# Attention inputs r and k loaded as 96 rows instead of 128, and pair products of the second layer moved to one engine

**Trace summary.** The page is one execution under the profiler, slowest core; times in us unless marked ns, Lnnn a source line. Parts: engine busy times, 40 slices in busy tenths (PEclk is TensorE's granted clock), DMA queues, the critical chain, the costliest instruction groups (busy, mean ns, idle before and its releaser), DMA issues.

```text
span 273.2 us, 12959 instructions
## 1 busy us (share of the span) xinstructions
PE 252.5 (92%) x5427; PEld 196.8 (72%) x5427; DVE 158.8 (58%) x345; ACT 137.7 (50%) x334; POOL 128.4 (47%) x144
## 2 busy tenths in 40 slices
PE   5966699999999999989999998979999899999995
PEld 4655588888888888865565564545555599999994
DVE  2354557897878879684335244399862974334420
ACT  4455548888877888755422231311011855545541
POOL 3754446786868768630979794167530000000000
PEclk9999979999999999999999999999999999999999
DMA  6946629999999999969989999300000022222222
GB/s 213 383 141 201 218 63 303 336 314 396 373 349 384 349 354 347 375 213 388 337 252 390 385 416 407 117 0 0 2 0 1 0 89 88 86 87 88 86 86 86
DMA packets 28490, 59.44 MB, mean 218 GB/s; under 512 B 2480, under 2 KB 21552, under 8 KB 28464
## 3 DMA queue, kind: packets, MB, share of 16 engines
q1 hardware_dynamic: 28464, 59.11, 60.6%
HBM read 54.38 MB, written 4.72 MB: 216 GB/s over the span
## 4 chain that ended last, share of the span: by engine, by line
PE 80%; issue 5%; DVE 5%; POOL 4%; ACT 4%; DMA 1%; POOLq 0%; DVEq 0%; ACTq 0%
PE bank L1059 21%; PE xp L1059 17%; PE cum L1059 16%; PE sc L1059 11%; PE bank L1135 5%; POOL kk L516 4%; PE bank L1172 3%; ACT e_neg L596 2%; PE bank L1301 2%; PE xp L1104 2%; PE xp L1301 1%; DMA w_in<-in_w_dram 1%; PE sc L1336 1%; DVE qq L989 1%; DVE qq L985 1%
## 5 line engine op out<-in xcount | busy, mean ns | idle before, releaser
L516 POOL TENSOR_TENSOR kk<-rk_in,e_neg 128x512 f32<-128x512 f32 x24 | 28.3, 1181 | 33.9 <-ACT e_neg L596 33.9
L1059 PE MATMUL bank<-g_hi,c_hi 128*128 128x384 f32 x96 | 32.2, 335 | 0.8 <-DVE g_lo L1019 0.8
L1059 PE MATMUL bank<-g_lo,c_hi 128*128 128x384 f32 x96 | 32.1, 334 | 0.0
L1059 PE MATMUL bank<-g_hi,c_lo 128*128 128x384 f32 x96 | 32.1, 334 | 0.0
L522 POOL TENSOR_TENSOR rkT<-rk_in 128x512 f32<-128x512 f32 x24 | 30.7, 1279 | 0.0
L560 POOL TENSOR_TENSOR cc<-c_row 128x512 f32<-128x512 f32 x24 | 27.5, 1145 | 5.1 <-PE bank L1301 4.0
L782 ACT ACTIVATE o_sb<-bank,row_scale 128x384 f32<-128x384 f32 x24 | 14.0, 582 | 27.5 <-PE bank L1059 27.5
L578 POOL TENSOR_TENSOR q<-bT,aT 128x512 f32<-128x512 f32 (+1 forms) x12 | 16.6, 1385 | 18.2 <-DVE qq L989 9.2
L1035 DVE TENSOR_TENSOR c_lo<-ccT_a,c_hi 128x512 fp32r<-128x512 f32 x18 | 12.5, 692 | 20.5 <-ACT c_hi L770 20.3
L529 POOL TENSOR_TENSOR z<-v_in,bon 128x384 f32<-128x384 f32 x24 | 20.0, 834 | 8.1 <-issue 5.6
L596 ACT ACTIVATE e_neg<-cum 128x520 f32<-128x520 f32 x24 | 14.5, 603 | 14.2 <-PE cum L1059 14.2
(11 more groups left out here) (193 smaller groups left out, 596.4 us busy)
## 6 DMA issues: line engine op xcount, KB each, us to landing
rk_in<-in_rk_dram SPq DMA_DIRECT2D x24, 512.0 KB, 5.1
w_early<-in_moe_w_dram SPq DMA_DIRECT2D x12, 512.0 KB, 5.9
w_early<-in_moe_w_dram SPq DMA_DIRECT2D x8, 768.0 KB, 7.5
w_late<-in_moe_w_dram SPq DMA_DIRECT2D x4, 1536.0 KB, 10.0
w_early<-in_moe_w_dram SPq DMA_DIRECT2D x4, 1536.0 KB, 8.9
w_in<-in_w_dram SPq DMA_DIRECT2D x24, 192.0 KB, 4.3
v_in<-in_v_dram SPq DMA_DIRECT2D x24, 192.0 KB, 5.2
out_dram<-o_sb SPq DMA_DIRECT2D x24, 192.0 KB, 1.9
```

What stands on the lines that cost most here:

```text
L516: g.tensor_tensor(by_chunk(kk[:, n % 2]), by_chunk(rk_in[:, n % RKB, 1]), dec, ALU.mult).then_inc(kk_done, 1)
L1059: return t_.matmul(o, lhsT, rhs, start=start, stop=stop, skip_group_check=True)
```

**Old kernel.**

| | before |
|---|---|
| device time, median of 3 | 275.98 us (275.5 to 278.36) |
| the profiled execution's own time | 274.91 us |
| its span in the trace | 273.2 us |
| PE busy | 252.5 us (92%) |
| DVE busy | 158.8 us (58%) |
| ACT busy | 137.7 us (50%) |
| POOL busy | 128.4 us (47%) |
| granted TensorE clock, mean | 0.993 |
| chain that ended last | PE 80%, issue 5%, DVE 5%, POOL 4%, ACT 4%, DMA 1% |
| `rk_in` loads | 24, 512 KB each, 5.1 us from issue to landing |
| all DMA | 59.44 MB, mean 218 GB/s |

**Reference program.**

```python
for t in range(S):                                   # attention, state 48 x 48 per head
    y[:, :, t] = r_t @ (state + (u * k_t) outer v_t)
    state = w_t[..., None] * state + k_t outer v_t
x = y as (3072, 384)
logits = x @ phi                                     # phi (384, 32): 8 experts x 4 slots
d = softmax of logits over tokens;  c = softmax over slots
slot_input = d.T @ x
slot_out[e] = relu(slot_input[e] @ w1[e]) @ w2[e]    # w1 (384, 1024), w2 (1024, 384)
x = c @ slot_out
out = ((x @ w_a) * (x @ w_b)) @ w_out                # 384 -> 1536 -> 384
```

**Modification.** The channels of r and k lie on the partitions as 16 groups of three and one row of zeros per head, where before 48 channels were followed by 16 rows of zeros. The first four tiles are loaded whole, zeros included; the later 20 come in three transfers, each of every fourth row (32 rows, 128 KB), and leave the zeros of the ring in place. `lnw` and `u` follow the same order. The mirrored products of the second layer are made by DVE instead of POOL.

```diff
+    DG = 3
+        def n_load_rk(n):
+            return 1 + n // RKB * DG
...
-                sp.dma_start(rk_in[:, n % RKB].rearrange("p i a t -> p (i a t)"), rk[n]).then_inc(load_rk[n % RKB], 16)
+                if n < RKB:
+                    sp.dma_start(rk_in[:, n % RKB].rearrange("p i a t -> p (i a t)"), rk[n]).then_inc(load_rk[n % RKB], 16)
+                else:
+                    for j in range(DG):
+                        sp.dma_start(rk_in[j::DG + 1, n % RKB].rearrange("p i a t -> p (i a t)"),
+                                     rk[n, j::DG + 1]).then_inc(load_rk[n % RKB], 16)
...
-            g.memset(lnw[:, :, :, D:DP], 0.0).then_inc(pool_const, 1)
+            g.memset(lnw.rearrange("p b h (i j) -> p (b h i) j", j=DG + 1)[:, :, DG:], 0.0).then_inc(pool_const, 1)
...
-                pool.wait_ge(load_rk[n % RKB], 16 * n_load(n, RKB))
+                pool.wait_ge(load_rk[n % RKB], 16 * n_load_rk(n))
...
-            for t in range(F2 // P):
-                if t == 0:
-                    pool.wait_ge(aT_done, 1)
-                    pool.wait_ge(bT_done, 1)
-                if t == 4:
-                    pool.wait_ge(bT_done, 2)
-                if t >= 2:
-                    pool.wait_ge(q_done, t - 1)
-                d = FIRST_D if t == 0 else 1
-                g.tensor_tensor(q2[:, t % 2, (d - 1) * NS:].rearrange("p (d i) -> p d i", i=NS), slots_of(bT, t, ND + 1 - d),
-                                shifted(aT, t, d, ND + 1 - d), ALU.mult).then_inc(q2_done, 1)
...
-                s.activation(lnw[:, n % 2, :, 0:D], w_in[:, n % 2], ACT.Ln).then_inc(lnw_done, 1)
+                s.activation(lnw[:, n % 2].rearrange("p h (i j) -> p (h i) j", j=DG + 1)[:, :, 0:DG],
+                             w_in[:, n % 2].rearrange("p h (i j) -> p (h i) j", j=DG), ACT.Ln).then_inc(lnw_done, 1)
...
+            def multiply_mirrored(t, d0=1, d1=ND + 1):
+                return ve.tensor_tensor(q2[:, t % 2, (d0 - 1) * NS:(d1 - 1) * NS].rearrange("p (d i) -> p d i", i=NS),
+                                        slots_of(bT, t, d1 - d0), shifted(aT, t, d0, d1 - d0), ALU.mult)
...
-            multiply_pairs(0, 0, FIRST_D)
-            link(ve.tensor_tensor(q2[:, 0, 0:(FIRST_D - 1) * NS].rearrange("p (d i) -> p d i", i=NS), slots_of(bT, 0, FIRST_D - 1),
-                                  shifted(aT, 0, 1, FIRST_D - 1), ALU.mult))
+            multiply_pairs(0, 0, FIRST_D).then_inc(q1_done, 1)
+            multiply_mirrored(0, 1, FIRST_D).then_inc(q2_done, 1)
+            dve.wait_ge(q1_done, 1)
+            dve.wait_ge(q2_done, 1)
             add_pairs(0, 1, FIRST_D).then_inc(q_begun, 1)
             multiply_pairs(0, FIRST_D, ND + 1).then_inc(q1_done, 1)
-            dve.wait_ge(q1_done, 1)
-            dve.wait_ge(q2_done, 1)
+            multiply_mirrored(0, FIRST_D, ND + 1).then_inc(q2_done, 1)
+            dve.wait_ge(q1_done, 2)
+            dve.wait_ge(q2_done, 2)
             add_pairs(0, FIRST_D, ND + 1).then_inc(q_done, 1)
             for t in range(1, F2 // P):
...
                 multiply_pairs(t).then_inc(q1_done, 1)
+                multiply_mirrored(t).then_inc(q2_done, 1)
...
-                dve.wait_ge(q1_done, t + 1)
-                dve.wait_ge(q2_done, t + 1)
+                dve.wait_ge(q1_done, t + 2)
+                dve.wait_ge(q2_done, t + 2)
                 add_pairs(t).then_inc(q_done, 1)
```

More of the change, by code:

```diff
@@ L55, in decay_attention_into_two_moe_layers @@
     DBL = NS + HALF
-    assert H * D == DM and B * NS == P and HP * P == 512 and DM == KT * P
+    assert D % DG == 0 and D // DG * (DG + 1) == DP and H * D == DM and B * NS == P and HP * P == 512 and DM == KT * P
     assert NQ == 6 and NQ * NPAIR == KT * F and F2 // P == 12
@@ L823, in decayed_queries @@
             def decayed_queries(n):
-                dve.wait_ge(load_rk[n % RKB], 16 * n_load(n, RKB))
+                dve.wait_ge(load_rk[n % RKB], 16 * n_load_rk(n))
                 if n >= 2:
@@ L1473, in channelwise @@
     def channelwise(x):
-        x = x.reshape(b, a, 2, q, p, d).transpose(3, 0, 2, 5, 1, 4).reshape(q * b, 2, d, a * p)
-        return _np.pad(x, ((0, 0), (0, 0), (0, p // 2 - d), (0, 0))).reshape(q * b, p, a * p)
+        x = x.reshape(b, a, 2, q, p, d).transpose(3, 0, 2, 5, 1, 4).reshape(q * b, 2 * d // 3, 3, a * p)
+        return _np.pad(x, ((0, 0), (0, 0), (0, 1), (0, 0))).reshape(q * b, p, a * p)
     def tokenwise(x):
         return x.reshape(b, h, q, p, d).transpose(2, 0, 3, 1, 4).reshape(q * b, p, h * d)
-    u_blk = _np.zeros((2, p // 2, a, 32), dtype=inputs["u"].dtype)
+    u_blk = _np.zeros((2, d // 3, 4, a, 32), dtype=inputs["u"].dtype)
     for i in range(2):
-        u_blk[i, 0:d, :, i] = inputs["u"][i::2].T
+        u_blk[i, :, 0:3, :, i] = inputs["u"][i::2].T.reshape(d // 3, 3, a)
     laid = {
```

**Estimate beforehand.** TensorE was taken to bound the attention and, after its first tiles, the second layer. 276.0 - 0.6 us for the second layer gave 275.4, perhaps 0.2 less for a lighter start: 275.2 us, range 273.4 to 276.6.

**Outcome.** New time over old: 0.9887, so faster.

| | before | after |
|---|---|---|
| device time, median of 4 | 276.38 us (275.5 to 278.36) | 272.5 us (271.22 to 273.47) |
| ratio | | 0.9887 (95% interval 0.9844 to 0.9931) |
| the profiled execution's own time | 274.91 us | 273.47 us |
| its span | 273.2 us | 271.8 us |
| granted clock, mean of the profiled execution | 0.993 | 1.000 |

The kernel became 1.1% faster, about 3.1 us by the ratio. The profiled execution of after is the slowest of its four, so the two traces show only 1.4 us of it. Ratios leave out executions more than 1.5% above the fastest of their kernel; where an experiment has many of those, its spread is given beside its ratio.

A forecast was written before the change was run, and what follows sets the result against it.

The forecast's parts named there:

- the loads were given 0 us: Attention: a quarter fewer bytes in 20 loads, about 6.5 us of DMA time outside the chain of waits, gains 0 us.
- a lighter start: Start of the attention: the lighter loads give perhaps 0.2 us, taking the forecast from 275.4 to 275.2 us.
- the pair products: Start of the second layer: with all products on DVE, TensorE gets tile 1 near 181.3, some 0.8 us earlier.
- 0.2 us given back at tile 2: Second layer, tile 2: second copies of bT (0.7 us) come in between and return 0.2 us of the gain.
- 2.75 were allowed: Second layer, first tile: six DVE operations take about 2.75 us with gaps, so tile 1 starts near 179.1.
- TensorE set the pace: Second layer after tile 2: TensorE needs 2.58 us a tile, DVE 2.2, so nothing more is won.
- The feared slow side: Attention: Ln over runs of three takes twice 0.52 us, delays e_neg, costs 6 us, near 281; 0.07 for slower by over 1%.
- The issues on the sync engine: Attention: two further load issues per unit fall on the sync engine, which has room for them; no cost given.

**Why the prediction was wrong.**

The time, 272.5 us (ratio 0.9887, 0.9844 to 0.9931), is below the forecast range of 273.4 to 276.6 us and below the forecast 275.2. Forecast was a gain of 0.8 us, and the ratio says 3.1.

**The step that failed: the loads were given 0 us, with at most 0.2 us for a lighter start.** The argument was that in the stretch 60 to 70 us TensorE is busy 9.85 of 10 us and DMA is not in the chain. That is true of this stretch: with three transfers in units 10 to 23 alone the ratio was 0.9981 (0.9947 to 1.0015). But it was read from the middle of the attention and applied to its start. With the loads changed alone the kernel took 273.59 us against 276.5 (ratio 0.9874, 0.9824 to 0.9925), and with only the six loads of the first 40 us changed it was 0.9932 (0.9892 to 0.9972). Putting the whole loads back into the changed kernel left 0.9956 (0.9917 to 0.9996), so they are worth 1.9 us there. (The saved 20 times 128 KB at 392 GB/s are 6.7 us of DMA time, not 6.5; nothing hung on it.)

**The main cause of the outcome is the shape of these early loads, about 1.9 us of 3.1; the pair products give 1.1 us.** By the times alone the two parts can't be put in order: the pair products changed alone gave 0.9936 (0.9898 to 0.9974), and each ratio is good to about 1 us. The traces show where each acts. From the decayed keys of unit 8, near 50 us, to those of unit 23 all nine kernels with whole loads or 32-row transfers take 65.0 to 65.1 us, whatever their loads. Up to unit 8 the five with whole early loads take 51.2 us on average, the four with 32-row transfers 49.5. These are single executions, and they overlap: 49.59 us with whole loads, 50.39 in the changed kernel.

In the first 45 us TensorE waits again and again until about 1.5 us after a packet of its code, 16 KB, has come through the same DMA engines as the data; "issue" in the chain of waits there is read as this wait. Across the traces the start of the third packet goes with the shape of the early loads. The third column counts it from the end of the stall before, so that it doesn't depend on how fast TensorE came there:

| early loads of r and k | third code packet starts at | after the stall before it | next stall of TensorE | decayed keys of unit 8 at |
|---|---|---|---|---|
| one transfer of 128 rows (before) | 21.91 us | 2.7 us | 2.31 us | 50.65 us |
| the same (the change with whole loads) | 21.92 | 2.5 | 2.03 | 52.42 |
| the same (three transfers only from unit 10 on) | 21.27 | 2.3 | 1.77 | 49.59 |
| the same, one load 4.8 us later | 22.52 | 2.9 | 2.58 | 53.37 |
| the same (pair products alone changed) | 21.42 | 2.5 | 0.63 (half clock) | 50.20 |
| three transfers, of 126, 1 and 1 rows | 21.76 | 2.0 | 2.05 | 51.54 |
| one transfer of 96 neighbouring rows | 22.29 | 2.8 | 1.00 (half clock) | 51.82 |
| three transfers of 32 rows (after) | 20.60 | 1.5 | 0.94 | 50.39 |
| the same, pair products as before | 20.65 | 1.2 | none (half clock) | 49.10 |
| the same, in the early units only | 20.80 | 0.8 | 0.40 | 50.15 |
| four transfers of 32 rows, all bytes | 20.16 | 0.9 | 0.39 | 48.36 |

"Half clock" marks the traces in which TensorE ran at 1.2 GHz from 19 to 20 us on, for 3.4 us, and so came later to the end of its code: there the stall is short, and the time was lost before it. The pieces of 32 rows let the packet through 0.5 to 2.4 us earlier, by these rows. Saved bytes are not needed for it: four transfers with every byte still gave 0.9935 (0.9895 to 0.9974). In the five kernels with one transfer of 128 rows the packet starts within 0.5 us of the landing of the load of unit 5 (20.86 to 22.16 us), which was issued at 17.3 to 17.6. That the packet waits behind the data of a large transfer is the reading of these rows; no run shows the order inside a DMA engine. The 32-row transfers also take longer to issue, 1.8 us for three against 0.4 for one, and no run parts that from their size.

The granted clock adds to the effect. In the trace of before a stall of 1.77 us ended at 32.79 us, and then TensorE ran at half clock from 33.8 to 37.2 us, which costs at most half of these 3.4 us. It is not the stall alone: in the changed kernel one of 2.04 us at the same place had no such stretch behind it. In the first 45 us the five traces with whole loads have seven such stretches, the four with 32-row transfers two. One stretch lowers the mean clock by 0.5 x 3.4 / 273 = 0.006. The four executions of the changed kernel had mean clocks of 0.993 to 1.000, those of the kernel before a median of 0.981. The average over the executions rose from 0.985 to 0.989 with the six early loads changed alone, so somewhat under one stretch an execution was saved, and with the later loads changed alone it stayed at 0.985. At the start of the second layer one stretch cost 1.2 us (below). If it costs as much in the attention, about 1 us of the 1.9 comes by way of the clock; this is an estimate.

**The pair products: right mechanism, size too small.** Here tile 0 and tile 1 are the first two of the 12 tiles of the second layer. Forecast was that TensorE would get tile 1 0.8 us earlier, less 0.2 us given back at tile 2. Both the trace of the full change and that of the pair products alone show TensorE getting tile 1 4.70 us after DVE began, where it was 5.83: 1.13 us. DVE needed 2.44 us for tile 0 where 2.75 were allowed. The 0.2 us were not given back: in the trace of the full change tile 2 was ready at 182.99 us and TensorE was busy until 183.42. After that TensorE set the pace, as forecast. From the decayed keys of unit 23 to the end it is 156.3 us in the three traces with the products on DVE, and 157.5 in five of the eight with them on POOL. In the other three of these the clock fell to half for 3.4 us at the start of the second layer, and it is 158.6 us. None of the three with DVE has this. Whether moving the products prevents it isn't shown by so few; it would explain why this part alone measured 1.8 us (0.9936) and not 1.1, which the interval holds too.

**The feared slow side did not come.** Ln over runs of three elements took 522 ns where it took 516.

**The issues on the sync engine had room**, as forecast: TensorE stayed at 9.85 of 10 us in 60 to 70 us.

**What to carry to other kernels.**

Read the chain of waits separately for the start of a kernel: time named "issue" there can be the engine waiting for its code, which shares the DMA engines with the data, and then the shape of the first loads matters though no load is ever waited for. A stretch where TensorE is full says nothing about it. Compare the same milestone over several traces: the two of this change alone showed 0.26 us in the start. Where rows are left out of a transfer, leave out every fourth and not the last quarter: with three transfers of every fourth row the kernel took 273.6 us, with one transfer of 96 neighbouring rows 286.6 us (four of 13 executions below 279).

**What was not expected of the hardware.**

- 96 neighbouring rows per load lowered the rate of the full DMA engines from 365 to 265 GB/s between 60 and 110 us, in an execution of 286.78 us, while 4 times 32 rows at a step of four kept 362. The Trainium skill, in "SBUF — State Buffer" (section "Door 1: The DMA port swizzle"), puts partitions 0 to 63 on eight ports and 64 to 127 on the other eight. Rows 0 to 95 then load the first eight twice as much as the others, and every fourth row loads all alike; the measured order agrees.
- Three transfers of 126, 1 and 1 rows instead of one of 128 moved 269 GB/s and cost 7.8%. The Trainium skill, in "DMA: Bandwidth & Descriptors" (section "Why a DMA increments its semaphore by 16 and not by 1"), uses the largest number of engines up to 16 that divides the rows. By that rule 126 rows run on 14 engines. The packet counts agree: three transfers of 32 rows bring 3,120 packets under 512 B where one of 128 rows brings 2,480, 32 more in each of 20 units, but 126 + 1 + 1 rows bring 2,480 too, as 14 + 1 + 1 engines would.
- An add on DVE that took 0.69 us by itself took 1.56 us beside a product on POOL. So DVE with three operations for each tile (2.04 us from tile to tile) was no slower than DVE with two and POOL with one (2.24 us).
